# Intermediate rows of an expert's further tiles turned through memory, with a quarter of the second layer taken ahead

### Which function is being tuned?

```python
def _moe2_ref(x, w_skip, w_gate, w1, w2):      # x 4608 x 512, w1 8 x 512 x 1024, w2 8 x 1024 x 512
    out = x.copy()
    do_compute = x @ w_skip > 0
    xc = x[do_compute]
    logits = xc @ w_gate
    e_idx = np.argmax(logits, axis=1)
    ...                                        # gate_w: softmax weight of the chosen expert
    for e in range(E):
        mask = e_idx == e
        h = np.maximum(xc[mask] @ w1[e], 0.0)
        y[mask] = gate_w[mask, None] * (h @ w2[e])
    out[do_compute] = xc + y
    return out
```

### What does the change do?

The first tile of each series still transposes h on TensorE. For every further tile ("next_tile") VectorE turns h in blocks of 32 x 32 into h_blocks, a DMA on ScalarE's queue writes them to memory (h_turned), a second one reads them back in an order in which each partition holds one hidden column, and ScalarE and VectorE make high and low parts from there. The hidden columns then lie in another order, so the rows of w2 are laid out to match, and the relu of first tiles writes in that order. TensorE's order changes: it does both halves of the next tile's first layer in a row, finishes the present tile, and then takes the first two of eight steps of the next tile's second layer ahead (moved_down): most of them into a separate bank that VectorE adds to x_held, the last matmul into the usual one. The second half of the weight split jobs of VectorE and the last three of ScalarE move from the first tile to the end of the series. The last tile is no longer followed by a first half layer. Further edits, left out below, read the ends of the series from another part of the table and move buffers.

```diff
+    h_turned = nc.dram_tensor("h_turned", (FH, 4, 32, 4, P), F32, kind="Internal").ap()
...
-        x_next = wide[:, wide_free:wide_free + DM]
+        x_next = wide[:, 4 * DM:5 * DM]
+        h_blocks = wide[:, 5 * DM:5 * DM + F].rearrange("p (f n) -> p f n", f=FH)
+        h_moved = wide[:, 5 * DM + F:5 * DM + 2 * F].rearrange("p (f n) -> p f n", f=FH)
+        assert 5 * DM + 2 * F == (E + 1) * DM and F == FH * 512
+        def by_lane(a):
+            return a.rearrange("p (b i q) -> p q b i", q=4, i=32)
+        def in_order(a):
+            return a.rearrange("p (q b i) -> p q b i", q=4, i=32)
+        def by_blocks(a):
+            return a.rearrange("p b (a j) -> p a b j", j=32)
+        def in_blocks(a):
+            return a.rearrange("p (a b j) -> p a b j", a=4, j=32)
...
-            def turn_h(k, f):
-                pe.wait_ge(relu_done, 2 * k + f + 1)
+            def turn_h(n, f):
+                pe.wait_ge(relu_done, 2 * n + f + 1)
                 for t in range(4):
                     mm = pe.transpose(ht_ps[f][:, t * P:(t + 1) * P], h_rows[:, t * P:(t + 1) * P], ident[:, :])
                 mm.then_inc(eh_turned, 1)
+            PART = 2
             def down(par, ts):
                 for t in ts:
                     for n, (h, w) in enumerate(((HL, W2H), (HH, W2L), (HH, W2H))):
                         mm = pe.matmul(y_ps[0][:, :], h[:, t, :], w[par][:, t, :],
                                        start=t == 0 and n == 0, stop=t == ET - 1 and n == 2)
-                if ET - 1 in ts:
-                    mm.then_inc(ey_done, 1)
+                    if t == PART - 1:
+                        mm.then_inc(half_done, 1)
+                    if t == ET // 2 - 1:
+                        mm.then_inc(ey_half, 1)
+                    if t == ET - 1:
+                        mm.then_inc(ey_done, 1)
+            def moved_down(k, par):
+                pe.wait_ge(half_taken, k)
+                pe.wait_ge(hh_done, 2 * k + 1)
+                for t in range(PART):
+                    for n, w in enumerate((W2L, W2H)):
+                        pe.matmul(y_ps[1][:, :], HH[:, t, :], w[par][:, t, :], start=t == 0 and n == 0, stop=False)
+                pe.wait_ge(hl_done, 2 * k + 1)
+                for t in range(PART - 1):
+                    mm = pe.matmul(y_ps[1][:, :], HL[:, t, :], W2H[par][:, t, :], start=False, stop=t == PART - 2)
+                mm.then_inc(half_done, 1)
+                pe.wait_ge(y_ready, 16 * k + 32)
+                pe.matmul(y_ps[0][:, :], HL[:, PART - 1, :], W2H[par][:, PART - 1, :], start=True, stop=False)
             def first_half(k, par):
                 pe.wait_ge(xl_done, k + 1)
                 up(par, 0)
-            def last_tile(k, e, par, next_par):
-                turn_h(k, 0)
+            def first_down(k, par):
+                pe.wait_ge(hl_done, 2 * k + 1)
+                pe.wait_ge(y_ready, 16 * k + 32)
+                down(par, range(PART))
+            def second_down(k, par):
+                down(par, range(PART, ET // 2))
+                pe.wait_ge(hl_done, 2 * k + 2)
+                down(par, range(ET // 2, ET))
+            def first_tile(k, e, par):
+                turn_h(e + SOON, 0)
                 weights_by(e, EXPERT_JOBS // 2)
+                pe.wait_ge(blocks_ready, 2 * k)
                 up(par, 1)
                 turn_rows(k + 1)
                 weights_by(e, EXPERT_JOBS)
-                pe.wait_ge(hl_done, 2 * k + 1)
-                pe.wait_ge(y_ready, 16 * k + 32)
-                down(par, range(1))
-                turn_h(k, 1)
-                down(par, range(1, ET // 2))
+                first_down(k, par)
+                turn_h(e + SOON, 1)
+            def next_tile(k, par):
+                pe.wait_ge(xl_done, k + 2)
+                for f in range(FH):
+                    pe.wait_ge(blocks_ready, 2 * k + f + 1)
+                    up(par, f)
+                down(par, range(PART, ET // 2))
+                turn_rows(k + 2)
                 pe.wait_ge(hl_done, 2 * k + 2)
                 down(par, range(ET // 2, ET))
-                first_half(k + 1, next_par)
-            def expert_tile(k, e, par, next_par, last=False):
-                turn_h(k, 0)
-                weights_by(e, EXPERT_JOBS // 2)
-                up(par, 1)
-                turn_rows(k + 1)
-                weights_by(e, EXPERT_JOBS)
-                pe.wait_ge(hl_done, 2 * k + 1)
-                pe.wait_ge(y_ready, 16 * k + 32)
-                down(par, range(ET // 2))
-                turn_h(k, 1)
-                if last:
-                    weights_by(e + 1, EXPERT_JOBS // 4)
-                first_half(k + 1, next_par)
-                pe.wait_ge(hl_done, 2 * k + 2)
-                down(par, range(ET // 2, ET))
+                moved_down(k + 1, par)
...
             def expert(e, par, more):
                 lo = pe.value_load(bounds[0:1, e:e + 1], min_val=0, max_val=N // P + E)
                 last = pe.value_load(bounds[0:1, e + E + 3:e + E + 4], min_val=0, max_val=N // P + E)
+                first_tile(lo, e, par)
                 with pe.If(last > lo):
                     with pe.Fori(lo, last) as k:
-                        expert_tile(k, e, par, par)
+                        next_tile(k, par)
                 if more:
-                    expert_tile(last, e, par, 1 - par, more)
-                else:
-                    last_tile(last, e, par, 1 - par)
+                    weights_by(e + 1, EXPERT_JOBS // 4)
+                    pe.wait_ge(blocks_ready, last * 2 + 1)
+                    first_half(last + 1, 1 - par)
+                second_down(last, par)
...
-                act.activation(h_rows, h_ps[f][:, :], ACT.Relu).then_inc(relu_done, 1)
-            def hi_of_h(k, f):
-                act.wait_ge(eh_turned, 2 * k + f + 1)
+                act.activation(by_lane(h_rows), in_order(h_ps[f][:, :]), ACT.Relu).then_inc(relu_done, 1)
+            def write_h(k, f):
+                act.wait_ge(blocks_ready, 2 * k + f + 1)
+                act.dma_start(h_turned[f].rearrange("a i q n -> (a i) (q n)"), h_blocks[:, f, :]).then_inc(h_written, 16)
+            def read_h(k, f):
+                act.wait_ge(hl_done, 2 * k + f - 1)
+                act.wait_ge(h_written, 32 * k + 16 * f + 16)
+                act.dma_start(h_moved[:, f, :].rearrange("p (a n) -> p a n", a=4),
+                              h_turned[f].rearrange("a i q n -> (i q) a n")).then_inc(h_back, 16)
+            def hi_of_moved(k, f):
+                act.wait_ge((ey_half, ey_done)[f], k)
+                act.wait_ge(h_back, 32 * k + 16 * f + 16)
+                act.activation(by_blocks(HH[:, 4 * f:4 * f + 4, :]), in_blocks(h_moved[:, f, :]),
+                               ACT.Relu).then_inc(hh_done, 1)
+            def hi_of_h(n, f):
+                act.wait_ge(eh_turned, 2 * n + f + 1)
                 keep(HH[:, 4 * f:4 * f + 4, :].rearrange("p t n -> p (t n)"), ht_ps[f][:, :]).then_inc(hh_done, 1)
...
+            def split_next(e, par, more, reload, jobs):
+                for j in jobs if more else ():
+                    split2(e + 1, 1 - par, j)
+                    if reload and j >= LAG:
+                        load_behind(e + 2, j - LAG)
+            def first_tile(k, n, e, par, more, reload, late=False, ends=None):
+                hi_of_h(n, 0)
                 for j in range(EXPERT_JOBS - LATE, EXPERT_JOBS) if late else ():
                     load_behind(e + 1, j)
-                split_next((0, 1))
+                split_next(e, par, more, reload, (0, 1))
                 relu2(k, 1)
                 hi_of_x(k + 1)
                 copy_next(k + 1)
                 if ends is not None:
                     act.wait_ge(bounds_ready, 1)
-                    ends.extend(read_bounds(0, 4))
-                split_next((2, 3, 4))
-                hi_of_h(k, 1)
+                    ends.extend(read_ends(0, 4))
+                split_next(e, par, more, reload, (2, 3, 4))
+                hi_of_h(n, 1)
                 if ends is not None:
-                    ends.extend(read_bounds(4, 7))
-                split_next((5, 6))
-                relu2(k + 1, 0)
-                if ends is not None:
-                    ends.extend(read_bounds(7, E + 1))
-                split_next((7,))
-                for j in range(EXPERT_JOBS - LAG, EXPERT_JOBS - LATE) if reload else ():
-                    load_behind(e + 2, j)
+                    ends.extend(read_ends(4, E))
+            def next_tile(k):
+                write_h(k + 1, 0)
+                read_h(k + 1, 0)
+                write_h(k + 1, 1)
+                hi_of_x(k + 2)
+                hi_of_moved(k + 1, 0)
+                read_h(k + 1, 1)
+                hi_of_moved(k + 1, 1)
+                copy_next(k + 2)
...
             def expert(e, par, more, reload, late):
-                lo, hi = ends[e], ends[e + 1]
-                expert_tile(lo, e, par, more, reload, late)
```

(111 more changed lines are left out.)

### What does the profiler show before the change?

How to read it: one execution, slowest core, us unless ns; L and a number is a source line. 1 busy time by engine, 2 the same in 40 slices (tenths; PEclk the granted TensorE clock), 3 DMA queues, 4 the chain that set the end, 5 groups by cost and what they waited for, 6 DMA issues and landing times.

```text
span 1312.2 us, 20850 instructions
## 1 busy us (share of the span) xinstructions
PE 1305.5 (99%) x6950; PEld 1152.5 (88%) x6950; DVE 915.6 (70%) x2165; ACT 790.1 (60%) x1777; POOL 363.5 (28%) x330
## 2 busy tenths in 40 slices
PE   9999999999999999999999999999999999999999
PEld 8998999999998999999899999988887888888887
DVE  5767979798897979789797978867649763233232
ACT  4766858677675858677585867745448652222222
POOL 6223323232333323233342424211121111111111
DMA  7432313131131303122131313143629631111110
GB/s 286 148 130 82 113 35 111 29 121 49 53 113 37 112 27 124 45 66 100 41 109 41 109 45 100 34 144 85 245 93 331 237 123 40 48 40 40 47 40 27
DMA packets 61578, 124.66 MB, mean 95 GB/s; under 512 B 11848, under 2 KB 20296, under 8 KB 61360
## 3 DMA queue, kind: packets, MB, share of 16 engines
q1 hardware_dynamic: 44496, 88.98, 20.7%
q10 hardware_dynamic: 10880, 20.97, 4.6%
q0 software_dynamic: 6112, 13.56, 3.3%
HBM read 99.14 MB, written 27.08 MB: 96 GB/s over the span
## 4 chain that ended last, share of the span: by engine, by line
PE 98%; DVE 1%; ACT 0%; POOL 0%; issue 0%; DVEq 0%; ACTq 0%
PE h_ps L765 31%; PE y_ps L780 30%; PE h_ps L877 13%; PE y_ps L891 13%; PE pair_ps L746 4%; PE pair_ps L728 2%; PE pair_ps L885 2%; PE t_ps L735 1%; PE t_ps L863 1%; PE h_ps L681 0%; PE pair_ps L716 0%; PE pair_ps L689 0%; PE y_ps L707 0%; PE pair_ps L707 0%; PE pair_ps L946 0%
## 5 line engine op out<-in xcount | busy, mean ns | idle before, releaser
L765 PE MATMUL h_ps<-rows_t_hi,weights_lo 128*128 128x384 f32 (+1 forms) x772 | 261.1, 338 | 0.2 <-DVE rows_t_lo L1246 0.2
L765 PE MATMUL h_ps<-rows_t_hi,weights_hi 128*128 128x384 f32 (+1 forms) x772 | 260.4, 337 | 0.0
L765 PE MATMUL h_ps<-rows_t_lo,weights_hi 128*128 128x384 f32 (+1 forms) x772 | 259.1, 336 | 0.0
L1313 DVE SCALAR_TENSOR_TENSOR products<-scratch,wide 128x512 f32<-128x512 f32 x297 | 238.9, 805 | 7.4
L780 PE MATMUL y_ps<-weights_hi,g_lo 128*128 128x512 f32 x576 | 228.6, 397 | 1.2 <-DVE g_lo L1292 1.0
L780 PE MATMUL y_ps<-weights_lo,g_hi 128*128 128x512 f32 x576 | 226.6, 393 | 0.0
L1073 ACT ACTIVATE scratch<-h_ps 128x384 f32<-128x384 f32 x192 | 94.5, 492 | 218.8 <-PE h_ps L765 217.2
L780 PE MATMUL y_ps<-weights_hi,g_hi 128*128 128x512 f32 x576 | 225.7, 392 | 0.0
L1292 DVE TENSOR_TENSOR g_lo<-scratch,g_hi 128x384 fp32r<-128x384 f32 x192 | 123.8, 645 | 80.0 <-ACT g_hi L998 76.9
L998 ACT ACTIVATE rows_t_hi<-pair_ps 64x256 fp32r<-64x256 f32 (+2 forms) x195 | 86.1, 441 | 116.8 <-PE pair_ps L885 113.2
L765 PEld LDWEIGHTS h_ps<-rows_t_hi,weights_lo 128*128 128x128 f32 x772 | 145.2, 188 | 12.2 <-DVE rows_t_lo L1246 4.4
(11 more groups left out here) (189 smaller groups left out, 2497.1 us busy)
## 6 DMA issues: line engine op xcount, KB each, us to landing
qk_raw<-in_qk SPq DMA_DIRECT2D x60, 512.0 KB, 3.5
expert_raw<-in_w ACTq DMA_DIRECT2D x30, 512.0 KB, 6.3
expert_raw<-in_w SPq DMA_DIRECT2D x22, 512.0 KB, 6.1
out<-scratch SPq DMA_DIRECT2D x12, 768.0 KB, 3.7
x_rows<-scratch SPq DMA_DIRECT2D x12, 768.0 KB, 5.8
v_raw<-in_v SPq DMA_DIRECT2D x66, 128.0 KB, 2.1
scratch<-in_w ACTq DMA_DIRECT2D x10, 512.0 KB, 5.7
wide<-in_w_out SPq DMA_DIRECT2D x7, 512.0 KB, 5.9
```

Source lines behind the costliest of these rows:

```text
L765: mm = pe.matmul(h_ps[f % 2][:, begin:end], w[:, f // PAIR, kt, fs], x[:, z, kt, begin:end], start=kt == 0 and n == 0, stop=kt == KT - 1 a ...
L1313: dve.scalar_tensor_tensor(products[:, :], x2_sb[:, t, :], 1.0, gate_w[:, e, :], ALU.mult, ALU.mult, accum_out=logits[:, t, e:e + 1]).then ...
```

### How fast was the old version?

| what | before |
|---|---|
| median of 3 runs | 1314.22 us (1314.17 to 1314.52) |
| the profiled execution | 1314.01 us |
| its span | 1312.2 us |
| granted TensorE clock | 1.0 |
| TensorE matmul busy | 1305.5 us (99%) |
| VectorE, ScalarE, GpSimd busy | 915.6, 790.1, 363.5 us |
| chain that ended last | TensorE 98%, VectorE 1% |

### What happened to the run time?

Slower: a run takes 1.7% more time than it did.

| what | before | after |
|---|---|---|
| median | 1314.37 us (1314.17 to 1315.31, 4 runs) | 1336.59 us (1335.5 to 1338.3, 4 runs) |
| ratio to before | | 1.0169 (95% interval 1.0151 to 1.0186) |
| span of the profiled execution | 1312.2 us | 1335.4 us |
| TensorE matmul busy | 1305.5 us | 1302.4 us |
| VectorE busy | 915.6 us | 966.5 us |

The account below looks back on a forecast made before the run. TensorE was taken to bound the kernel, so only its removed work and new waits count: 1314.2 - 9 + 5 = 1310 us, 1309 with a little for lighter first tiles; range 1297 to 1323.

Parts of the forecast that it names:

- The gain of 0.88 us for a tile's transposes, 17.6 us in all: On TensorE, each of 20 further tiles loses two sets of four transposes of h, 0.44 us each: 17.6 us.
- The trip of 6.3 us before hand-overs, against 7.3 us of cover: First half's turn 0.7, write and read 2.5 each, ScalarE pass 0.6; TensorE has about 7.3 us of other work: barely fits.
- VectorE then makes the low part and finishes the previous tile: Before TensorE's last matmul of the quarter, these two VectorE steps cost about 0.3 us.
- The ring of 11.5 to 12.3 us through the second half's read: Turn, three transfers, two ScalarE passes, low part, final addition; TensorE alone 11.46; taken as 11.9, so 9 us gained.
- The loss of 5 us at the starts of series, by trips behind weight loads: Trip queues behind 512 KB weight loads landing in 6.3 us; 2 us lost in some of seven series, 5 us.
- a little for the lighter first tiles: At first tiles of series, an unpriced small gain that takes the forecast from 1310 to 1309 us.
- The strongest way to the other side: Transfers of 3 us or more in 512-byte pieces stretch the ring to 13 us: 1335 worst, 1322 likelier; slower 0.30.

Follow-up runs that it names:

- the fastest version: The changed kernel with nothing taken ahead, the first tile of a series in TensorE's old order and the relu reading PSUM with a stride: 1308.2 us, ratio 0.9941.

### Why was the prediction wrong?

The main cause: in a further tile (any but the first of a series) the trip of h through memory, the low part, the finish of the present tile and the next tile's first half of matmuls form a ring of 13.5 us, where TensorE alone needs 11.4 and the kernel before took 12.33. The ring closes because TensorE takes the quarter (the first two of eight steps of the next tile's second layer) ahead: without it, the trip kept, a tile took 11.44 us. In the twelve middle tiles of one long series 1.19 us are lost each, and that series carries 15.5 of the 23 us by which the span grew.

- **The gain of 0.88 us for a tile's transposes, 17.6 us in all.** Right. With three of four transposes left out in 20 tiles of the kernel before, it took 12 us less, 0.1 us for each of 120. With the trip kept and nothing taken ahead, a tile of the long series took 11.44 us instead of 12.33. So 0.9 us are gained in each of 20 tiles and 2.1 us of waiting are laid on top in the long series.

- **The trip of 6.3 us before hand-overs, against 7.3 us of cover.** This step failed, by its largest terms. Write and read were set at 2.5 us each, from plain loads of 128 and 512 KB. The profile shows 3.4 to 3.8 us for the first half's write in the long series and 2.8 to 3.1 for its read, so that the trip from the first turn to the high part's end took 8 us, and TensorE waited 0.6 to 1.0 us for it in each tile there. The write was slow because the gather of the next rows, another 256 KB, ran beside it: with 16 of 128 rows gathered the first half's write fell to 2.0 to 2.3 us, the tile from 13.52 to 12.05, and the kernel to a ratio of 1.0029 to before (1.0169 with the change). With nothing taken ahead the gather no longer started 1 us ahead of the write, and the write took 2.0 us with all 128 rows gathered. So 2.5 us was enough for a write out of the gather's way and not for one beside it, and about 0.4 us too little for the read. The Trainium skill bears on this, in "DMA: Bandwidth & Descriptors", section "Latency and other measured facts": a transfer's fixed cost is mostly the round trip to memory, and grows with the load on it. The trace fits: writes took 2.0 us at the shortest and 3.8 at the longest, for the same 256 KB; no run here separates latency from shared bandwidth.

- **"VectorE then makes the low part and finishes the previous tile", about 0.3 us.** Too small. Both come between the moved half and TensorE's last matmul of the quarter, 0.9 and 0.74 us. TensorE had 0.9 us of matmuls to cover them and waited another 0.17 and 0.54 us, 0.7 together. With the finish put before the low part the tile fell by 0.69 us, to 12.83, and the kernel from a ratio of 1.0169 to 1.0103.

- **The ring of 11.5 to 12.3 us through the second half's read.** This step failed as well: a ring was forecast, but the wrong one. The forecast followed ScalarE's order (first half, then second half's read, low part, final addition). The chain never passes the second half: it goes through TensorE, whose next first half of matmuls (3.0 us) can't start until the quarter is done, and comes back to the turn: turn 0.7, write 3.5, read 3.1, high part 0.6, low part 0.9, finish 0.7, last matmul 0.5 and first half 3.0 make 13.0 us, with hand-overs 13.5. TensorE does its work in order, and that closes the ring: taking work ahead put the trip's result in front of matmuls that don't need it.

- **The loss of 5 us at the starts of series, by trips behind weight loads.** Some 7.8 us were lost outside the long series, but little of it by the forecast's mechanism: over the starts of the three series with weight loads beside them TensorE waited 1.7 us in all for the moved half. What was missed is the relu: reordered, it went from 0.60 to 1.09 us, which lay in TensorE's way in first tiles. With it in plain order the first single tiles fell from 12.69 to 12.3 us, and the kernel by about 3 us, though the intervals overlap; with nothing taken ahead, curing it gave 3 us too (ratio 0.9941 for 0.9971). The later single tiles took 13.3 us (12.6 before), and 13.2 even with the plain relu: there TensorE also waited for the next x, with two steps of the second layer to cover it instead of four. The Trainium skill has a rule that fits in "SBUF — State Buffer", section "Door 1: The DMA port swizzle": SBUF has lines of 16 bytes, and every access that crosses into a new one pays. The relu wrote every fourth 4-byte element, so each write fell into a new line; reading PSUM with a stride of 128 columns and writing in a row, it took 591 ns. The same page of the Trainium skill warns of slow strided PSUM patterns for matmuls; here ScalarE's read showed no such cost.

- **The moved weight splits.** The prediction gave them no price of their own, only "a little for the lighter first tiles". They aren't the cost, and they were worth far more than a little: with them back in the first tile the kernel took 1353 us, some 16 us more than with the change, because VectorE then reached the first turn of a series up to 5 us late. They hurt even where the moved half had a tile's slack (ratio to before 1.0039 with them in the first tile, 0.9941 without), where the chain shows ScalarE's queue standing on the write with the next x behind it. Part of either loss may be the weight loads that come sooner with the splits; no run separates them.

- **The strongest way to the other side**, transfers of 3 us or more that stretch the ring to 13 us, 1322 to 1335 us, is near what happened: 1336.6 us, with tiles of 13.5. Its number is partly luck: it blamed 512-byte pieces, which are the read's (2.8 to 3.1 us), while the longer transfer was the write in rows of 2 KB beside the gather, and its ring was the one through the second half. It should have had more than 0.30: cover and trip differed by 1 us, from transfers that no row priced at this size, direction or company.

What stays open: why TensorE stood for 3.2 us behind a single tile in the fastest version. The DMA engines were full of weight loads in that stretch, and the profile names nothing. It shows one piece of 16 KB on an instruction queue begun within the stop (between 1007.5 and 1008 us), but not for which engine, and another at 995 us went by without a stop; that TensorE waited for its code is a guess, which no run tested.

The change had a gain in it. With nothing taken ahead, the first tile of a series in its old order on TensorE, and the relu reading with the stride, the kernel took 1308.2 us, ratio 0.9941 (0.9924 to 0.9957), against 1.0169 with the change.

### What carries over to other kernels?

When work leaves the busiest engine for a trip over other engines, draw the ring from the trip's start to its next start, through the in-order engine that consumes it as well, and add its terms at the price that they have beside the transfers of the same moment. If the sum is near what the engine needs alone, put the consumer later, not earlier: here one piece of work taken ahead turned 0.9 us gained in each tile into 1.2 us lost. A queue that waits for a transfer also holds back everything behind it, so look at what else that engine must hand over.

### What did the runs show of the hardware?

- The write of 256 KB in rows of 2 KB took 2.0 us at its shortest, less than its read in pieces of 512 bytes (2.8 to 3.1 us). With a gather of the same size issued 1 us ahead of it the write took 3.4 to 3.8 us; with 16 of the 128 rows gathered, 2.0 to 2.3.
- A ScalarE pass over 128x512 took 597 ns with plain operands, 1091 ns with every fourth element written in SBUF, and 591 ns with a stride of 128 columns read from PSUM.
- VectorE's turn of 128x512 in 32x32 blocks from PSUM took 716 ns, about what its other passes over that size take (691 to 745).
- After 3.2 us without work TensorE's granted clock was still 0.95 over the next stretch and then 0.50 for seven matmuls, 0.43 us apart instead of 0.23. The pause cost some 1.4 us more than itself.
